# Crossing the row and column halves of a triangular solve in a delta-rule recurrence

**Profile.** The page is one execution under the profiler, slowest core; times in us unless marked ns, Lnnn a source line. Parts: engine busy times, 40 slices in busy tenths (PEclk is TensorE's granted clock), DMA queues, the critical chain, the costliest instruction groups (busy, mean ns, idle before and its releaser), DMA issues.

```text
span 934.1 us, 27223 instructions
## 1 busy us (share of the span) xinstructions
PE 886.0 (95%) x10977; PEld 750.3 (80%) x10978; DVE 466.5 (50%) x970; ACT 411.8 (44%) x745; POOL 194.2 (21%) x146
## 2 busy tenths in 40 slices
PE   4578999999999999999999999979999999999998
PEld 4577778788878887878788887768989898898987
DVE  8999678745874587446732253352224232232221
ACT  4135754754465446543643465613332333333232
POOL 3000000000000000000000032517667460575211
PEclk9679999999999999989999999999999999999999
DMA  8009856653755366535553777318677452552100
GB/s 334 4 4 329 319 198 227 260 189 136 241 192 195 130 227 218 199 106 167 182 181 110 241 279 289 107 58 289 211 253 295 152 202 76 195 212 83 61 24 6
DMA packets 33153, 167.70 MB, mean 180 GB/s; under 512 B 4862, under 2 KB 8100, under 8 KB 27170
## 3 DMA queue, kind: packets, MB, share of 16 engines
q1 hardware_dynamic: 26402, 136.51, 41.1%
q0 software_dynamic: 6560, 29.70, 8.9%
q10 hardware_dynamic: 96, 0.10, 0.0%
HBM read 143.08 MB, written 23.40 MB: 178 GB/s over the span
## 4 chain that ended last, share of the span: by engine, by line
PE 85%; DVE 7%; issue 3%; ACT 2%; DMA 2%; POOL 1%; ACTq 0%; DVEq 0%; POOLq 0%
PE ACC L1292 7%; PE HP L1279 7%; PE ACC L1293 7%; PE ACC L1294 7%; PE HP L1281 6%; PE HP L1280 6%; PE HP L1669 5%; PE ACC L1700 4%; PE ACC L1701 4%; PE ACC L1702 4%; PE HP L1671 4%; PE HP L1670 4%; PE P L1156 3%; PE P L1680 3%; PE P L1198 1%
## 5 line engine op out<-in xcount | busy, mean ns | idle before, releaser
L401 POOL TENSOR_TENSOR we_l<-raw_e,we_h 128x768 fp32r<-128x768 f32 x16 | 29.7, 1872 | 567.8 <-ACT we_h L539 567.8
L505 ACT ACTIVATE relu<-HP 128x512 f32<-128x512 f32 x96 | 57.4, 598 | 196.7 <-PE HP L1281 196.7
L819 DVE TENSOR_TENSOR h_l<-h,h_h 128x512 fp32r<-128x512 f32 x96 | 66.4, 692 | 131.3 <-ACT h_h L513 131.0
L1292 PE MATMUL ACC<-h_h,ring 128*128 128x512 f32 x288 | 117.8, 409 | 2.8 <-DVE h_l L819 2.8
L1279 PE MATMUL HP<-x_h,ring 128*128 128x512 f32 x288 | 117.9, 410 | 1.6 <-DVE x_l L812 1.6
L1293 PE MATMUL ACC<-h_h,ring 128*128 128x512 f32 x288 | 113.3, 393 | 0.0
L1294 PE MATMUL ACC<-h_l,ring 128*128 128x512 f32 x288 | 113.0, 392 | 0.0
L1281 PE MATMUL HP<-x_l,ring 128*128 128x512 f32 x288 | 112.6, 391 | 0.0
L1280 PE MATMUL HP<-x_h,ring 128*128 128x512 f32 x288 | 112.6, 391 | 0.0
L1511 POOL TENSOR_TENSOR we_l<-raw_e,we_h 128x1536 fp32r<-128x1536 f32 (+2 forms) x24 | 84.1, 3524 | 20.3 <-DMA we_h<-in_w 19.9
L1613 DVE TENSOR_TENSOR hT_l<-P,hT_h 128x512 fp32r<-128x512 f32 x60 | 38.7, 686 | 93.6 <-ACT hT_h L1562 93.6
(11 more groups left out here) (229 smaller groups left out, 1665.0 us busy)
## 6 DMA issues: line engine op xcount, KB each, us to landing
ring<-w_scratch SPq DMA_DIRECT2D x80, 768.0 KB, 4.5
raw_e<-in_w SPq DMA_DIRECT2D x16, 1536.0 KB, 6.6
w_scratch<-ring SPq DMA_DIRECT2D x16, 768.0 KB, 4.7
we_h<-in_w POOLq DMA_DIRECT2D x6, 1536.0 KB, 9.3
kT<-in_kT SPq DMA_DIRECT2D x6, 1024.0 KB, 7.8
kk<-in_k SPq DMA_DIRECT2D x6, 1024.0 KB, 6.8
qT<-in_qT SPq DMA_DIRECT2D x6, 1024.0 KB, 6.9
we_h<-in_w POOLq DMA_DIRECT2D x6, 1024.0 KB, 6.2
```

What stands on the lines that cost most here:

```text
L1292: pe.matmul(ACC[m][:, :], wout_h[:, cols], h_h[n % 2][:, :], start=f == 0, stop=False)
```

**Old kernel.**

| what | value |
|---|---|
| median of 3 runs | 933.91 us (931.85 to 935.74) |
| profiled execution, its own time | 935.84 us |
| profiled execution, span | 934.1 us |
| TensorE matmul busy | 886.0 us (95% of the span) |
| VectorE busy | 466.5 us (50%) |
| ScalarE busy | 411.8 us (44%) |
| POOL busy | 194.2 us (21%) |
| chain that ended last | PE 85%, DVE 7%, issue 3%, ACT 2%, DMA 2%, POOL 1% |
| stage of 190 to 283 us | PE busy 91.90 of 93.00 us, DMA share 0.55 |

**Reference program.**

```python
def _attn_ref(q, k, v, beta):          # 4 x 8 heads, 768 positions, 48 wide
    k_n = k / (norm(k) + 1e-06)
    for t in range(S):
        y[:, :, t] = einsum('bhd,bhde->bhe', q[:, :, t], state)
        v_old = einsum('bhde,bhd->bhe', state, kt)
        state = state + bt * einsum('bhd,bhe->bhde', kt, vt - v_old)

def _moe_ref(x, w_in, w_out):          # 3072 tokens, 384 -> 2048 -> 384
    h = np.maximum(x @ w_in, 0.0)
    return h * h @ w_out

def _moe2_ref(x, w_gate, w1, w2):      # 8 experts, 384 -> 1024 -> 384
    expert_idx = argmax(x @ w_gate)
    out[mask] = gate_w[mask] * (relu(x[mask] @ w1[e]) @ w2[e])
```

**Change tried.** From t = 2 on (`CROSS`), the pairs whose number has the bit of four set hold their two heads in exchanged halves of the partitions: keys by position come from the host so, and the solve writes each of these pairs' results to the other half of the output than it reads from. The order of the solve's pairs alternates between the two kinds. The solve's results, the state updates and the scores change bank and column accordingly (`home`, `homed`), and the copies that take them have other views of the same size. The solve raises its semaphore by two at its end, no longer by one after each half.
The sums of squares of the keys, now partly in the exchanged half, are made by two reductions, and two small transfers from ScalarE's queue bring the exchanged ones home; square root and norms come one slot later. For t = 2 the squares and sums are made in the opening, before the second stage's slots.
Counts are made ahead of ranks, and the last stage's ranks go to another bank (`LAST_RK`). POOL's last two pieces of the experts' low weight parts wait until VectorE has made the marks of the fifth stage.

```diff
+CROSS = 2
+    LAST_RK = ACC[1][:, 0:B * NE]
+    def crossing(t, p):
+        return p // 4 % 2 if t >= CROSS else 0
+    def home(t, p):
+        g, i = p // 8, p % 8
+        return (g ^ i // 4, 4 * g + i % 4) if t >= CROSS else (g, i)
...
         def expert_lo(i):
             e, n, c = i // 8, i // 4 % 2, i % 4
             pool.wait_ge(cast_done, i + 1)
+            if i == 2 * WE // PART - 2:
+                pool.wait_ge(here_done, NCH - 1)
...
         def roots(t):
             act.wait_ge(ss_done, t + 1)
+            after(act, ss_in, 32 * (t - CROSS + 1))
...
+        def cross_sums(t):
+            act.wait_ge(ss_done, t + 1)
+            for half in range(2):
+                act.dma_start(by_crossing(ss)[half_of(half), :, 1, :],
+                              ss_far[half_of(1 - half), :].rearrange("p (c q) -> p c q", q=4)).then_inc(ss_in, 16)
...
         (ScalarE)
-            elif s == 1 and t == 1:
-                squares(2)
             elif s == 3 and t == 1:
                 roots(2)
...
-            elif s == 28 and t + 2 < NCH:
+            elif s == 26 and t + 2 < NCH:
+                cross_sums(t + 2)
+            elif s == 29 and t + 2 < NCH:
                 roots(t + 2)
         def opening(n):
             if n == 9:
                 for g in range(2):
                     copy_C1(1, g)
+                squares(2)
...
             elif n == 11:
                 copy_N(1, (0, 1))
+                cross_sums(2)
...
         def sum_squares(t):
...
+                dve.tensor_reduce(by_crossing(ss)[:, :, 0, :], sides[:, :, 0], AX.X, ALU.add)
+                dve.tensor_reduce(ss_far.rearrange("p (c q) -> p c q", q=4), sides[:, :, 1], AX.X,
+                                  ALU.add).then_inc(ss_done, 1)
...
         (solve)
             for g in range(2):
-                for i in range(8):
+                for i in (0, 4, 1, 5, 2, 6, 3, 7):
                     for half in range(2):
                         r, p = half_of(half ^ g), 8 * g + i
-                        last = pe.matmul(P[g][r, D * i:D * (i + 1)], TT[r, NP * par + p, :], R[r, p, :],
-                                         start=True, stop=True)
-                last.then_inc(sv_done, 1)
+                        far = crossing(t, p)
+                        bank, col = (far, 4 * g + i % 4) if t >= CROSS else (g, i)
+                        last = pe.matmul(P[bank][half_of(half ^ g ^ far), D * col:D * (col + 1)], TT[r, NP * par + p, :],
+                                         R[r, p, :], start=True, stop=True)
+                if t < CROSS:
+                    last.then_inc(sv_done, 1)
+            if t >= CROSS:
+                last.then_inc(sv_done, 2)
...
         (update_state)
-                        r, p = half_of(half ^ g), 8 * g + i
-                        last = pe.matmul(P[g][half_of(half), D * i:D * (i + 1)], kk[t % 2][r, par, p, :], U[r, p, 0:D],
+                        p = 8 * g + i
+                        x, col = home(t, p)
+                        r = half_of(half ^ x)
+                        last = pe.matmul(P[x][half_of(half), D * col:D * (col + 1)], kk[t % 2][r, par, p, :], U[r, p, 0:D],
                                          start=True, stop=True)
...
         (ranks)
-            pe.matmul(RK, upper[:, :], cols, start=True, stop=False)
+            for b in range(B):
+                last = pe.matmul(ADD, ones[:, :], cols[:, NE * b:NE * (b + 1)], start=b == 0, stop=b == B - 1)
+            last.then_inc(counted, 1)
+            order = RK if t < NCH - 1 else LAST_RK
+            pe.matmul(order, upper[:, :], cols, start=True, stop=False)
             for b in range(1, B):
-                pe.matmul(RK[:, NE * b:], ones[:, :], cols[:, 0:NE * (B - b)], start=False, stop=False)
-            for b in range(B):
-                last = pe.matmul(ADD, ones[:, :], cols[:, NE * b:NE * (b + 1)], start=False, stop=b == B - 1)
+                last = pe.matmul(order[:, NE * b:], ones[:, :], cols[:, 0:NE * (B - b)], start=False, stop=b == B - 1)
             last.then_inc(ranked, 1)
```

More of the change, by code:

```diff
@@ L69, in delta_tiles @@
             stril=[sb(f"stril{p}", [128, HC]) for p in range(2)], triu=[sb(f"triu{p}", [128, HC]) for p in range(2)],
-            small=sb("small", [128, 10, 2 * NP]))
+            small=sb("small", [128, 11, 2 * NP]))
 def dense_tiles(nc):
@@ L154, in front @@
     ss, root, guard, rn, rn2, ng = (small[:, n, :] for n in range(6))
+    ss_far = small[:, 10, 0:NP]
     norm, ngT = [small[:, 6 + p, :] for p in range(2)], [small[:, 8 + p, :] for p in range(2)]
@@ L168, in front @@
         "acc_done", "x1T_done", "x1_done", "x1_out", "lgT_done", "lgT_copied", "lg_done"))
-    r_consts, r_step, sh_done, exp_done, picked_done, ranked, gate_done, placed = (sem(x) for x in (
-        "r_consts", "r_step", "sh_done", "exp_done", "picked_done", "ranked", "gate_done", "placed"))
+    r_consts, r_step, sh_done, exp_done, picked_done, ranked, counted, gate_done, placed = (sem(x) for x in (
+        "r_consts", "r_step", "sh_done", "exp_done", "picked_done", "ranked", "counted", "gate_done", "placed"))
     here_done, parts_done, listed, turn_done = (sem(x) for x in ("here_done", "parts_done", "listed", "turn_done"))
@@ L176, in front @@
     consts, zeros, from_state, root_ready = sem("consts"), sem("zeros"), sem("from_state"), sem("root_ready")
-    swapped = sem("swapped")
+    swapped, ss_in = sem("swapped"), sem("ss_in")
     sq_done, ss_done, root_done, norm_step, ng_done, nv_done = (sem(x) for x in (
@@ L228, in block_cols, with by_crossing, homed, by_four @@
         return slice(BLK * (n % 2), BLK * (n % 2 + 1))
+    def crossing(t, p):
+        return p // 4 % 2 if t >= CROSS else 0
+    def by_crossing(sums):
+        return sums.rearrange("p (c x q) -> p c x q", x=2, q=4)
+    def home(t, p):
+        g, i = p // 8, p % 8
+        return (g ^ i // 4, 4 * g + i % 4) if t >= CROSS else (g, i)
+    def homed(tile, x):
+        return tile.rearrange("p (n q) d -> p n q d", q=4)[:, slice(1, 3) if x else slice(0, 4, 3)]
+    def by_four(bank, width):
+        return bank[:, 0:8 * width].rearrange("p (n q d) -> p n q d", n=2, q=4)
     def pairs(g):
@@ L477, in copy_U @@
             after(act, y_done, c)
-            act.activation(U[:, pairs(g), 0:D], per_pair(P[g], D), ACT.Copy).then_inc(u_done, 1)
+            if c < 2 * CROSS:
+                act.activation(U[:, pairs(g), 0:D], per_pair(P[g], D), ACT.Copy).then_inc(u_done, 1)
+            else:
+                act.activation(U[:, :, 0:D].rearrange("p (g x q) d -> p x g q d", x=2, q=4)[:, g], by_four(P[g], D),
+                               ACT.Copy).then_inc(u_done, 1)
         def copy_y(t, par, x, banks=P):
@@ L656, in sum_squares @@
             after(dve, root_done, t)
-            dve.tensor_reduce(ss, sq[:, :, :], AX.X, ALU.add).then_inc(ss_done, 1)
+            if t < CROSS:
+                dve.tensor_reduce(ss, sq[:, :, :], AX.X, ALU.add).then_inc(ss_done, 1)
+            else:
+                after(dve, ss_in, 32 * (t - CROSS))
+                sides = sq[:, :, :].rearrange("p (c x q) d -> p c x q d", x=2, q=4)
+                dve.tensor_reduce(by_crossing(ss)[:, :, 0, :], sides[:, :, 0], AX.X, ALU.add)
+                dve.tensor_reduce(ss_far.rearrange("p (c q) -> p c q", q=4), sides[:, :, 1], AX.X,
+                                  ALU.add).then_inc(ss_done, 1)
         def norms(t):
@@ L799, in new_state @@
             after(dve, s_new, 2 * (c - 1) + g + 1)
-            dve.tensor_tensor(St[(c + 1) % 2][:, pairs(g), 0:D], St[c % 2][:, pairs(g), 0:D], per_pair(P[g], D),
-                              ALU.add).then_inc(s_new, 1)
+            new, old = (St[n % 2][:, :, 0:D] for n in (c + 1, c))
+            if c < 2 * CROSS:
+                dve.tensor_tensor(new[:, pairs(g), :], old[:, pairs(g), :], per_pair(P[g], D), ALU.add).then_inc(s_new, 1)
+            else:
+                dve.tensor_tensor(homed(new, g), homed(old, g), by_four(P[g], D), ALU.add).then_inc(s_new, 1)
         def mask_scores(c, g, banks=P):
@@ L805, in mask_scores @@
             after(dve, y_done, c)
-            dve.tensor_tensor(MT[:, pairs(g), :], per_pair(banks[g], HC), triu[c % 2][:, :].unsqueeze(1).broadcast_to([128, 8, HC]),
-                              ALU.mult).then_inc(mt_done, 1)
+            mask = triu[c % 2][:, :].unsqueeze(1)
+            if c < 2 * CROSS:
+                dve.tensor_tensor(MT[:, pairs(g), :], per_pair(banks[g], HC), mask.broadcast_to([128, 8, HC]),
+                                  ALU.mult).then_inc(mt_done, 1)
+            else:
+                dve.tensor_tensor(homed(MT[:, :, :], g), by_four(banks[g], HC),
+                                  mask.unsqueeze(1).broadcast_to([128, 2, 4, HC]), ALU.mult).then_inc(mt_done, 1)
         def rows_lo(t):
@@ L862, in count @@
         def count(t):
-            dve.wait_ge(ranked, t + 1)
+            dve.wait_ge(counted if t == NCH - 1 else ranked, t + 1)
```

(34 more changed lines are left out.)

**Outcome.** The kernel now needs 0.89% less time.

The changed kernel takes 928.02 us (median of 7 runs, 926.3 to 930.28), the kernel before 933.91 us (median of 7, 931.1 to 938.24). The ratio is 0.9911 with a 95% interval of 0.9882 to 0.994, which is 8.3 us (5.6 to 11.0) of 933.91; the two medians alone differ by 5.9 us. Single runs of either kernel spread over 4 to 7 us.

A forecast was written before the change was run, and what follows sets the result against it. Taking TensorE to bound the kernel where the change acts, the prediction subtracted the solve, the end and the earlier counting: 933.9 - 7.4 - 0.5 - 0.4, about 925.6 us, range 921.5 to 930.0.

The forecast's parts named there:

- the solve: Recurrence chain: crossing gives the solve all four pairings from t = 2; 4 stages with 2 solves each, 8 x 0.92 = 7.4 us.
- The saved time: In the stages, 190 to 283 us: PE busy 91.90 of 93.00 us, so TensorE's saving comes straight out of the span.
- The end: End of the dense layer: moving POOL's pieces off VectorE's marks saves 0.9 us of TensorE's wait; half counted, 0.5 us.
- Counts ahead of ranks: End of the dense layer: VectorE's counting starts about 0.4 us earlier.
- The feared loss: Sum transfers land late behind ring loads, stalling ScalarE's root some 3 us per stage: 938 us; slower by over 0.5%: 0.03.

**Why the prediction was right.**

The measured 928.02 us lies within the range of 921.5 to 930.0 us, 2.4 us above the predicted 925.6. By the ratio, 0.9911 of 933.91 us, the gain is 8.3 us, which is the sum that was forecast; its interval, 5.6 to 11.0 us, is too wide to call that more than agreement. In the traces the parts come to 7.4 us at the solve, as forecast, and 1.3 us at the end of the dense layer, where 0.9 were forecast.

**The main cause is the solve.** Its 64 matmuls of 64x64 by 64x48 went from 2.00 to 1.08 us because they now use all four pairings of read half and written half of the array, not only the two in which both are equal. Eight solves at 0.92 us are 7.4 us. With the crossing alone the kernel took 927.54 us, 0.9909 of the time before; with everything but the crossing it took 935.59 us, 1.0008 of it. Alternating the two banks between matmuls, without crossing, left the solve at 2.00 us. With each of these solves made twice, crossed and uncrossed stood at 2.01 and 3.87 us per solve.

The Trainium skill's page "TensorEngine Tiling (Array Packing)", section "64×64 Mode (4 tiles)", lists four tiles for matmuls of this size, one for each pair of SBUF half (read) and PSUM half (written). The trace agrees that it pays to use all four: two pairings give 2.00 us, four give 1.08, a factor of 1.85.

**The saved time left the span at once.** The forecast took it that TensorE bounds the stages, so its saving needs no discount. In the trace the distance from a solve to the next recurrence product fell from 4.60 to 3.68 us, the full 0.92, with no new wait. The copies of the results have other views but the same sizes, and the ScalarE copies of 128x384 took 0.48 us in the median before and after.

**The end was undersized.** POOL's last two pieces of the experts' weights used to run beside VectorE's four token marks (`here_x`) and now wait until the marks are made. The forecast gave this 0.5 us, half of 0.9, because the moved pieces might hold up the copy of the logits. They do lie over that copy now, and it takes 0.29 us as before. TensorE's wait for the last h_l, VectorE's low part of the hidden values, fell from 1.42 to 0.56 us: 0.86 us. With POOL's wait alone removed the four marks took 4.21 us again, not 1.10, so POOL's pieces were what slowed them. Counts ahead of ranks removed 0.44 us between gates and counting, as forecast (0.4). Together that is 1.3 us up to the first gather of rows: 77.40 us from the last stage's gate logits in the kernel before, 76.07 in the changed one, and 76.94 with the counts ahead of ranks but POOL not waiting. In the profiled run of the changed kernel the gather itself then landed in 4.28 us instead of 3.63 and gave back 0.65. It looks like chance: with the same end but the crossing taken out it landed in 3.62 us, and in the other variants in 3.62 to 3.83.

The Trainium skill's page "SBUF — State Buffer", section "Who interferes with whom", says that a VectorE tensor_scalar in a two-port mode and a GpSimd instruction lock each other out for a whole instruction. The marks fit this: the first two of the four took 3.29 us beside POOL's two pieces, the other two 0.59 us from 606.74 us on, where the pieces end, and all four 1.10 us without them. That the marks run in such a mode is not shown here. The copy of the logits reads from PSUM and wasn't held up beside POOL.

**The feared loss didn't come.** The transfers of sums in pieces of 16 bytes were the way to a slower kernel. They landed in 2.4 us in the median, and the root followed its place in ScalarE's order without a wait, 6.2 us after the second issue (273.57 to 279.80). The slowest, 8.3 us, was one of the opening's pair, issued from 101.3 us on, and its root stood at 117.54 us.

**The profiled pair flatters the change a little.** The spans differ by 934.1 - 924.6 = 9.5 us, more than the 7.4 + 1.3 us that the parts explain. The traces differ besides in pauses of TensorE for which the profile names no releaser ("issue"), and in the clock after them. In the stretch around the second solve of the fifth stage, the kernel before (chain of waits):

```profile
412.95 1.85 issue
414.80 3.44 PE P L1156 x59
```

and the changed one:

```profile
406.79 2.06 issue
408.86 1.13 PE P L1213 x57
...
456.49 1.58 issue
```

Both paused there, for 1.85 and 2.06 us. In the kernel before, the granted clock stood at 0.64 from 412.6 to 422 us, and the 59 matmuls took 3.44 us, where 59 of 64 at the usual pace are 1.84; from the pause to the next scores it took 9.46 us. In the changed kernel the clock stayed at 1.00 after this pause, the solve took 1.13 us, and the same distance was 5.80 us, 2.7 us less than the faster solve explains. In turn the changed kernel's lead shrank by 3.1 us, from 465.10 - 455.26 = 9.84 to 480.17 - 473.45 = 6.72 us, around its pause at 456.49 us, where its granted clock was 0.76 from 456 to 463 us. These two nearly cancel. What is left of the surplus lies mainly in a pause of 0.90 us at 266.92 us and a wait of 0.63 us for POOL's weight parts ahead of 812.55 us, both in the kernel before alone. The time of one kernel varies likewise from run to run: with the crossing taken out it ran from 929.92 us at a mean granted clock of 0.985 to 942.6 us at 0.973. The 2.4 us between forecast and median are less than this spread and need no cause of their own.

**The pauses are most likely late instructions.** Their places are not random. Between 80 and 560 us the eight profiles show TensorE idle for over 0.1 us, with no releaser named, forty times. Count TensorE's recorded instructions, the sequencer's own included: in 39 of the forty it went on with one whose number is 194 and a multiple of 256, and it went on 1.23 to 1.55 us after a packet of 16,384 bytes on the instruction queue had landed. At the other 432 instructions with such numbers it stood for 0.1 us or less, and the last such packet had landed 3.4 us earlier in the median. At the pause of 412.95 us, for example, the packet landed at 413.51 and TensorE went on at 414.80. The doubling of eight solves adds 1,024 instructions, four times 256, and the queue moved four packets more (queue: packets, MB, share); the changed kernel, then the doubled crossed one:

```profile
q8 instruction: 75, 1.23, 0.5%
```

```profile
q8 instruction: 79, 1.29, 0.5%
```

The two doubled kernels number their instructions alike. The doubled crossed one, which asked for 128 matmuls with their 128 weight loads in 2.01 us, paused at five such places within its solves (5.9 us); the uncrossed one, with 3.87 us for as many, paused at two of the same five (2.4 us). That fits a limit on how fast a run of small matmuls can be fed. It is one profile of each, the same place brings a pause in one kernel and none in another (the kernel before had none where the changed one stood for 1.58 us), and no run changes the fetch alone, so the step from packet to pause stays argued. The Trainium skill's page "Runtime: NRT & Kernel Launch", section "Instruction fetch mechanics", says that the sequencer fetches its instructions by DMA in blocks of 16 KiB, 256 instructions, while it runs, and holds the cost mostly hidden. The step of 256 and the packets of 16,384 bytes agree with it; at these pauses, which lasted up to 2.06 us, the cost was not hidden if they are such fetches.

**What to carry to other kernels.**

Where two heads of at most 64 rows share the 128 partitions, compare the time of each product of equal shape: one that takes nearly twice its neighbours probably uses only half of the array's pairings of input and output halves. Where its output must stay in its input's half, exchange the halves of every second group and alternate the two kinds; it is worth its full saving only if TensorE bounds that stretch. Where TensorE pauses without a releaser in a run of small matmuls, look at whether a packet of the instruction queue landed just before it went on. Judge a gain under 1% by the ratio over many runs and by the term in the trace, not by two spans.

**What the runs showed of the hardware.**

- A pause of TensorE of about 2 us was followed by a lower granted clock in one execution (0.64 over 9.4 us with the pause in them, so partly at the 1.2 GHz level; matmuls of 128x128 by 128x512 took 0.43 us there and 0.23 us otherwise) and by full clock in another execution of nearly the same program, at the same place in the code.
- Two of POOL's fp32 subtractions of 128x768 in SBUF (3.66 us together) stretched four VectorE tensor_scalar marks from 1.10 to 4.21 us, but left VectorE's 128x128 copy out of PSUM at 0.29 us.
- 128 matmuls of 64x64 by 64x48 over four pairings took 2.01 us, 15.7 ns for each matmul with its weight load.
- In 39 of 40 pauses of TensorE without a named releaser (80 to 560 us, eight profiles), TensorE went on at an instruction whose number is 194 and a multiple of 256, 1.23 to 1.55 us after a 16,384-byte packet on the instruction queue had landed; at 432 other instructions with such numbers it stood for 0.1 us or less.
